# A router's one-hot tables turned so that tiles lie innermost, in 16 bits, with the lane table built in two wide instructions

## The chip, the cores and the metric

One NeuronCore of one Trainium2 chip runs the whole program. The metric is device time in microseconds (us), from several executions. The profile comes from one further execution.

## The reference

Three stages in float32: a gated linear attention, a top-1 mixture of experts over its output, and a feed-forward block. Cut to what matters here:

```
x = attention(q, k, v, a_re, a_im)            # 3072 tokens, width 384
xn = x / (norm(x) + 1e-6); en = expert_emb / (norm(expert_emb) + 1e-6)
logits = xn @ en.T / tau                      # 3072 x 8
expert_idx = argmax(logits, axis=1)
gate_w = softmax(logits)[arange(N), expert_idx]
for e in range(8):
    mask = expert_idx == e
    out[mask] = gate_w[mask] * (relu(x[mask] @ w1[e]) @ w2[e])
y = maximum(maximum(out @ c1, out @ c2), out @ c3) @ c_out
```

## The kernel before, in words

The tokens are 24 tiles of 128 (NI = 24 tiles, 128 lanes in the partitions), the experts are E = 8. The kernel sorts the tokens by expert into at most 31 tiles of 128 rows, each of one expert; with one spare that is NG = 32 columns in the router's tables.

**Attention** (`gated_attention`) works on 24 blocks in 12 pairs. A written-out software pipeline of 15 rounds sets the order on every engine: a round's front half prepares the gates of pair f, its middle finishes those of pair f-1, its back half multiplies with those of pair f-2. In the front half DVE clamps `are` (L458), ACT takes the logarithm and the inverse (L275, L277), POOL multiplies `tan <- aim, rinv` (L353), DVE squares it (L477), ACT and DVE go on to `logr` and `phi` (L302), PE sums them along time (L603, L607), ACT rounds the phase to whole turns (L252) and DVE takes the fraction (L437). Every queue is in program order. With each token tile DVE writes its eight logits into `raw_logits` (L395).

**Numbers.** Before POOL enters its loop of rounds it calls `Router.number` (call on L336), which fills tables of small numbers that the router compares with later. Its helper `numbers` (L702 to L704) makes one table with an `iota` in int32 and a `tensor_copy` that converts; each instruction waits for the one before it. The tables are `io_e` (expert numbers, 24 x 8), `io_p` (lane numbers, 128), `io_g` (tile numbers, 32), `io_i` (24 x 32), and three small ones.

**Routing** is the head of `experts` (L1129 to L1171 on DVE, L991 to L1003 on PE). DVE finds each token's expert and a one-hot of it (`onehot`), PE counts and ranks with two matmuls of ones, and DVE works out `slot`, the row that each token takes in the sorted order. `slot` is split into a tile number `hi` and a lane `lo`. To turn the map round (from slot to token) DVE builds `hi_hot` (is this tile number g), `hi_val` (the same times the token's tile, and times its row), and `lo_hot` (is this lane m). PE then adds up 24 matmuls, `lo_hot` of tile i as weights and `hi_val` of tile i as moving data, into `psM` (L1001). DVE turns that into row numbers (`slot_gather`, L1165 and L1166), POOL gathers rows by them (L931), and PE starts on the first expert tile (L946, then L957). `lo_hot` is made by 24 instructions, and each sixth one releases six matmuls (`SPAN = 6`):

```
for i in range(NI):
    ins = dve.tensor_scalar(lo_hot[:, i], io_p[:], lo[:, i:i + 1], None, ALU.is_equal)
    if i % SPAN == SPAN - 1:
        ins.then_inc(spans, 1)
```

**Experts and feed-forward** follow, both led by PE. Behind the copy of the first expert tile DVE does the softmax's arithmetic on all logits (`shift_logits`, L1118 to L1127), and behind the second the sum (L1114).

Of the kernel before, what the change touches and what calls it, by code (L numbers as in the profile page):

```python
# [15 lines left out]
P = 128  # L16
# [16 lines left out]
def gated_attention(nc, q, k, v, a_re, a_im, emb, tau, x_rows, ident, router, flag, xo, x_out, load_weights):  # L33
# [35 lines left out]
    with ExitStack() as ctx:  # L69
# [289 lines left out]
        def _(dve):  # L359
# [305 lines left out]
class Router:  # L665


    def __init__(self, nc, ctx, tokens, tiles, experts, width):
        def sb(name, shape, dt=F32):
            return ctx.enter_context(nc.sbuf_tensor(name, shape, dt))  # L670

        def sem(name):
            return ctx.enter_context(nc.semaphore(name))

        NI, NG, E = tokens // P, tiles + 1, experts
        self.tokens = tokens
# [5 lines left out]
        self.io_e, self.io_p, self.io_g = sb("io_e", [P, NI, E]), sb("io_p", [P, P], BF16), sb("io_g", [P, NG])  # L682
        self.io_i = sb("tile_less_tiles", [P, NI, NG], BF16)
        self.io_0, self.io_q, self.io_gp = sb("io_0", [P, 1]), sb("io_q", [P, 1]), sb("io_gp", [P, NG])
        self.follows, self.rounds = sb("follows", [P, E, NI]), sb("rounds", [P, E])
        self.links = sem("number_chain")

    def number(self, pool, zeroed):
        NI, E = self.raw.shape[1:]
# [16 lines left out]
        numbers(self.io_e[:].rearrange("p i e -> p (i e)"), [[0, NI], [1, E]], 0, 0, NI * E)  # L706
        numbers(self.io_p[:], [[1, P]], 0, 0, P)
        numbers(self.io_g[:], [[1, NG]], 0, 0, NG)
        numbers(self.io_i[:].rearrange("p i g -> p (i g)"), [[1, NI], [0, NG]], -NI, 0, NI * NG)
        numbers(self.io_0[:], [[0, 1]], 0, 1, 1)  # L710
        numbers(self.io_q[:], [[0, 1]], self.tokens, 1, 1)
        numbers(self.io_gp[:], [[P, NG]], 0, 0, NG)


def logits_of_rows(nc, x_rows, ident, router):
# [6 lines left out]
    NI, E = router.raw.shape[1:]  # L722
# [6 lines left out]
    with ExitStack() as ctx:  # L729
# [32 lines left out]
        def _(act):  # L762
# [13 lines left out]
            act.activation(router.raw[:].rearrange("p i e -> p (i e)"), psL, ACT.Copy)  # L776
# [27 lines left out]
def experts(nc, x_rows, x_out, y_rows, w1, w2, staged, parts, ident, slots, router, then_load):  # L804
# [12 lines left out]
    SPAN = 6  # L817
    io_e, io_p, io_g, io_i, io_0, io_q, io_gp = (router.io_e, router.io_p, router.io_g, router.io_i, router.io_0,
                                                 router.io_q, router.io_gp)

    with ExitStack() as ctx:
        def sb(name, shape, dt=F32):
            return ctx.enter_context(nc.sbuf_tensor(name, shape, dt))
# [4 lines left out]
        t3, best = sb("t3", [P, NI, E]), sb("best", [P, NI])  # L828
        onehot, incl = sb("onehot", [P, E, NI], BF16), sb("incl", [P, E, NI], BF16)
        place = sb("place", [P, E, NI])  # L830
        slot, hi, lo, off_lo = (sb(n, [P, NI]) for n in ("slot", "hi", "lo", "row_less_lo"))
# [12 lines left out]
        lg, ex = sb("lg", [P, NI, E]), sb("ex", [P, NI, E])  # L844
# [95 lines left out]
        def _(pe):  # L940
# [127 lines left out]
        def _(dve):  # L1068
# [22 lines left out]
            def step(g, r):  # L1091
# [26 lines left out]
            def shift_logits():  # L1118
# [3 lines left out]
                link(dve.tensor_reduce(mx[:], router.raw[:], AX.X, ALU.max))  # L1122
                for op, by, src in ((ALU.subtract, mx, router.raw), (ALU.mult, n2, lg)):
                    ins = dve.tensor_tensor(lg[:], src[:], by[:].unsqueeze(2).to_broadcast([P, NI, E]), op)
# [5 lines left out]
            link(dve.tensor_reduce(best[:], router.raw[:], AX.X, ALU.max))  # L1130
            link(dve.tensor_tensor(t3[:], router.raw[:], wide(best[:], E), ALU.is_ge))
# [472 lines left out]
def gated_moe_kernel(nc, q, k, v, a_re, a_im, emb, tau, w1, w2, c1, c2, c3, c_out, out):  # L1604
# [8 lines left out]
    with ExitStack() as ctx:  # L1613
# [35 lines left out]
        with ExitStack() as routing:  # L1649
# [10 lines left out]
            with ExitStack() as split:  # L1660
# [17 lines left out]
                experts(nc, x_rows, x_out, y_rows, w1, w2, staged, parts, ident, slots, router, ffn_weights)  # L1678
# [24 lines left out]
```

## Time and profile before

| | us |
|---|---|
| runs | 950.46, 952.75, 952.81 |
| median | 952.75 |
| profiled execution, its own time | 953.12 |
| its span | 951.4 |
| PE busy | 844.9 (89%) |
| DVE busy | 483.7 (51%) |
| ACT busy | 372.8 (39%) |
| POOL busy | 121.9 (13%) |

The profiled execution took 953.12 us, of which 951.4 us are the span of the core's instructions and 1.7 us lie around it. The attention fills about the first 295 us, the routing the next 20, the experts go on to about 628 us, and the feed-forward block takes the rest.

### The profile page before, as it was taken

How to read it: one execution, taken by the hardware profiler on the slowest of the kernel's cores; microseconds unless marked ns; L12 is line 12 of the kernel's file. 1: busy time of each engine (PE TensorE's matmuls, PEld its weight loads, DVE VectorE, ACT ScalarE, POOL GpSimd, SP SyncE). 2: the span in 40 equal slices, each digit the busy share in tenths (PEclk: the TensorE clock that was granted, in tenths of full speed). 3: DMA queues.
4: the chain of work that ended last, by engine and by line, in shares of the span. 5: the costliest groups of instructions: out<-in, count | busy, mean ns of one | idle time of the engine just before them, and what ended most of it. 6: DMA issues, size and time to landing. Idle time of an engine off the chain costs nothing. (4 is left out here: it accounts for less than half of the span.)

```text
span 951.4 us, 15427 instructions
## 1 busy us (share of the span) xinstructions
PE 844.9 (89%) x5232; PEld 742.8 (78%) x5233; DVE 483.7 (51%) x755; ACT 372.8 (39%) x583; POOL 121.9 (13%) x182
## 2 busy tenths in 40 slices
PE   1487989999883699999999999939999999999996
PEld 0376878888782589999999999828888888888886
DVE  4678788788666656445544533234333333333322
ACT  5777767777753424432443222142211111111110
POOL 4100111121010222122222221100000000000000
PEclk9699999899997799999999999959999999999999
DMA  8545555556540365144243410020101010100000
GB/s 175 112 89 103 119 107 101 110 108 155 172 118 19 95 245 181 37 181 167 66 171 126 133 49 28 26 75 1 34 17 50 18 50 17 50 8 25 8 25 34
DMA packets 171874, 80.96 MB, mean 85 GB/s; under 512 B 146292, under 2 KB 164604, under 8 KB 171816
## 3 DMA queue, kind: packets, MB, share of 16 engines
q1 hardware_dynamic: 167848, 68.00, 27.1%
q0 software_dynamic: 3968, 12.19, 3.8%
q8 instruction: 36, 0.59, 0.3%
q14 instruction: 22, 0.18, 0.1%
HBM read 64.38 MB, written 15.77 MB: 84 GB/s over the span
## 5 line engine op out<-in xcount | busy, mean ns | idle before, releaser
L1501 PE MATMUL fbank<-yT,wc 128*128 128x512 f32 x972 | 228.8, 394 | 1.4 <-DVE yT L1551 1.4
L1501 PEld LDWEIGHTS fbank<-yT,wc 128*128 128x128 f32 x972 | 182.5, 189 | 39.7 <-DVE yT L1551 1.8
L957 PE MATMUL ebank<-w_part,xT 128*128 x558 | 137.6, 400 | 2.0 <-DVE xT L1085 1.4
L986 PE MATMUL ebank<-w_part,hidT 128*128 x744 | 134.3, 336 | 2.8 <-DVE hidT L1096 2.8
L986 PEld LDWEIGHTS ebank<-w_part,hidT 128*128 128x128 f32 x744 | 129.7, 188 | 5.9 <-issue 3.4
L957 PEld LDWEIGHTS ebank<-w_part,xT 128*128 128x128 f32 x558 | 103.8, 190 | 23.8 <-issue 2.6
L1042 ACT ACTIVATE hidT<-ebank 128x512 fp32r<-128x512 f32 x62 | 33.7, 596 | 154.2 <-PE ebank L971 154.1
L1487 PE MATMUL fbank<-wo,hm 128*128 128x384 f32 x432 | 79.8, 337 | 4.4 <-DVE hm L1555 2.2
L1487 PEld LDWEIGHTS fbank<-wo,hm 128*128 128x128 f32 x432 | 75.8, 188 | 7.3 <-DVE ob L1578 3.1
L1530 ACT ACTIVATE top<-fbank 128x512 f32<-128x512 f32 x36 | 21.5, 598 | 147.8 <-PE fbank L1501 147.8
L1562 DVE TENSOR_TENSOR top<-fbank,top 128x512 f32<-128x512 f32 x36 | 24.9, 691 | 102.0 <-PE fbank L1501 102.0
L551 PE MATMUL bank<-QT,KT 96*128 96x128 f32 x384 | 57.9, 296 | 20.5 <-DVE score L364 19.3
L551 PEld LDWEIGHTS bank<-QT,KT 96*128 96x128 f32 x384 | 49.4, 201 | 27.5 <-ACT QT L235 16.7
L1109 DVE COPY yb<-ebank 128x384 f32<-128x384 f32 x31 | 17.2, 556 | 85.1 <-PE ebank L986 85.1
L1080 DVE TENSOR_TENSOR w_part<-wbuf,w_part x14 | 46.9, 3352 | 11.5 <-ACT w_part L1027 11.5
L1565 DVE TENSOR_TENSOR top<-fbank,top 128x512 f32<-128x512 f32 x36 | 24.9, 692 | 47.2 <-PE fbank L1501 47.2
L1519 ACT ACTIVATE yT<-fbank 128x512 fp32r<-128x512 f32 x18 | 10.8, 599 | 93.3 <-PE fbank L1475 93.3
L1089 DVE TENSOR_SCALAR hid<-ebank 128x512 f32<-128x512 f32 x31 | 21.4, 689 | 47.9 <-PE ebank L957 47.9
L1096 DVE TENSOR_TENSOR hidT<-ebank,hidT 128x512 fp32r<-128x512 f32 x62 | 39.9, 684 | 11.5 <-ACT hidT L1042 11.2
L1578 DVE TENSOR_SCALAR ob<-fbank,token_gate 128x384 f32<-128x384 f32 x24 | 14.8, 618 | 53.9 <-PE fbank L1487 53.9
L603 PE MATMUL bank<-phi,causal_turn 128*128 128x384 f32 x48 | 24.0, 586 | 17.2 <-ACT phi L302 17.2
L1027 ACT ACTIVATE w_part<-wbuf x14 | 39.0, 2786 | 0.0
(207 smaller groups left out, 1237.7 us busy)
## 6 DMA issues: line engine op xcount, KB each, us to landing
wbuf<-in_moe_w_dram SPq DMA_DIRECT2D x16, 1536.0 KB, 7.6
are<-in_a_re_dram SPq DMA_DIRECT2D x24, 192.0 KB, 3.4
aim<-in_a_im_dram SPq DMA_DIRECT2D x24, 192.0 KB, 3.6
qt<-in_q_dram SPq DMA_DIRECT2D x24, 192.0 KB, 3.6
kt<-in_k_dram SPq DMA_DIRECT2D x24, 192.0 KB, 3.7
vt<-in_v_dram SPq DMA_DIRECT2D x24, 192.0 KB, 3.6
x_rows<-xo SPq DMA_DIRECT2D x24, 192.0 KB, 2.5
yt<-y_rows SPq DMA_DIRECT2D x6, 768.0 KB, 4.6
```

Source lines behind the costliest of these rows:

```text
L551: ins = pe.matmul(psS[:, h], KT[:, n % 2, h0 + h], QT[:, n % 2, h0 + h], start=True, stop=True)
L603: pe.matmul(psT, causal_turn[:], phi[:, u], start=True, stop=True).then_inc(th_made, 1)
L957: ins = pe.matmul(psH[b][:], xT[x_part][:, p, k], w1s[w_part][:, bass.ds(half, 1), k, b * BANK:(b + 1) * BANK].rearrange("p a f -> p (a f) ...
L986: ins = pe.matmul(psY, hidT[h_part][:, c], w2s[w_part][:, bass.ds(half, 1), c].rearrange("p a d -> p (a d)"), start=n + c == 0, stop=n == ...
L1027: act.activation(half_of(parts[HI], n), half_of(stage, n), ACT.Copy).then_inc(done, 1)
L1042: act.activation(hidT[HI][:, b * CB:(b + 1) * CB], psHT[b], ACT.Copy).then_inc(hT_hi, 1)
L1080: dve.tensor_tensor(half_of(parts[LO], n), half_of(stage, n), half_of(parts[HI], n), ALU.subtract).then_inc(done, 1)
L1096: dve.tensor_tensor(hidT[LO][:, b * CB:(b + 1) * CB], psHT[b], hidT[HI][:, b * CB:(b + 1) * CB], ALU.subtract).then_inc(hT_lo, 1)
L1487: ins = pe.matmul(psO, hm[a][:, p, f, t * P:(t + 1) * P], wo[b][:, f], start=n + f == 0, stop=n == 2 and f == FC - 1)
L1501: ins = pe.matmul(psU[f % 2][j][:], wc[a][:, j, k, f * P:(f + 1) * P], yT[b][:, p, k], start=n + k == 0, stop=n == 2 and k == KD - 1)
L1562: dve.tensor_tensor(top[:, f % 2], psU[f % 2][1][:], top[:, f % 2], ALU.max).then_inc(u_two, 1)
L1565: dve.tensor_tensor(top[:, f % 2], psU[f % 2][2][:], top[:, f % 2], ALU.max).then_inc(u_max, 1)
```

## The change

Every table of the router with a tile index gets that index innermost: `raw_logits`, `io_e`, `t3`, `lg` and `ex` go from [tile, expert] to [expert, tile], `hi_hot`, `hi_val` and `io_i` from [tile, tile number] to [tile number, tile], and `lo_hot` from [tile, lane] to [lane, tile]. `hi` and `lo` are written as bf16 (`hi_b`, `lo_b`), as is `row_less_lo`. The lane numbers become a full table of 128 x 24 in bf16 (`lane_numbers`), the tile numbers one of 32 x 24 (`tile_numbers`). `lo_hot` is made by two instructions of 12 tiles each, and the matmuls read it and `hi_val` with a step of 24 elements. The buffer `yb` of the experts is now the attention's `xo`.

```
-        self.raw, self.ss = sb("raw_logits", [P, NI, E]), sb("ss", [P, NI])
+        self.raw, self.ss = sb("raw_logits", [P, E, NI]), sb("ss", [P, NI])
...
-        self.io_i = sb("tile_less_tiles", [P, NI, NG], BF16)
+        self.io_p, self.io_gi = sb("lane_numbers", [P, P, NI], BF16), sb("tile_numbers", [P, NG, NI], BF16)
+        self.io_i = sb("tile_less_tiles", [P, NG, NI], BF16)
...
-        numbers(self.io_p[:], [[1, P]], 0, 0, P)
+        lanes = self.io_p[:].rearrange("p m i -> p (m i)")
+        for part in range(P // NG):
+            numbers(lanes[:, part * NG * NI:(part + 1) * NG * NI], [[1, NG], [0, NI]], part * NG, 0, NI * NG)
...
+        numbers(self.io_gi[:].rearrange("p g i -> p (g i)"), [[1, NG], [0, NI]], 0, 0, NI * NG)
...
-                dve.tensor_reduce(router.raw[:, i], psX[:, :, D2:D2 + E].rearrange("p a e -> p e a"), AX.X,
+                dve.tensor_reduce(router.raw[:, :, i], psX[:, :, D2:D2 + E].rearrange("p a e -> p e a"), AX.X,
...
-    SPAN = 6
+    SPAN = NI // 2
...
-        lo_hot = sb("lo_hot", [P, NI, P], BF16)
-        hi_hot, hi_val = sb("hi_hot", [P, NI, NG], BF16), sb("hi_val", [P, NI, 2, NG], BF16)
+        lo_hot = sb("lo_hot", [P, P, NI], BF16)
+        hi_hot, hi_val = sb("hi_hot", [P, NG, NI], BF16), sb("hi_val", [P, 2, NG, NI], BF16)
...
-        yb = sb("yb", [P, 2, DM])
+        yb = xo
...
-                ins = pe.matmul(psM, lo_hot[:, i], hi_val[:, i].rearrange("p a g -> p (a g)"), start=i == 0,
+                ins = pe.matmul(psM, lo_hot[:, :, i], hi_val[:, :, :, i].rearrange("p a g -> p (a g)"), start=i == 0,
...
-            link(dve.tensor_reduce(best[:], router.raw[:], AX.X, ALU.max))
+            link(dve.tensor_reduce(best[:], router.raw[:].rearrange("p e i -> p i e"), AX.X, ALU.max))
...
-            link(dve.tensor_reduce(best[:], t3[:], AX.X, ALU.min))
-            dve.tensor_tensor(onehot[:].rearrange("p e i -> p i e"), t3[:], wide(best[:], E), ALU.is_equal
+            link(dve.tensor_reduce(best[:], t3[:].rearrange("p e i -> p i e"), AX.X, ALU.min))
+            dve.tensor_tensor(onehot[:], t3[:], inner(best[:], E), ALU.is_equal
...
-            link(dve.tensor_tensor(hi_hot[:], inner(io_g[:], NI), wide(hi[:], NG), ALU.is_equal))
-            dve.tensor_tensor(hi_val[:, :, 0], hi_hot[:], io_i[:], ALU.mult)
-            dve.tensor_tensor(hi_val[:, :, 1], hi_hot[:], wide(off_lo[:], NG), ALU.mult)
-            for i in range(NI):
-                ins = dve.tensor_scalar(lo_hot[:, i], io_p[:], lo[:, i:i + 1], None, ALU.is_equal)
-                if i % SPAN == SPAN - 1:
-                    ins.then_inc(spans, 1)
+            link(dve.tensor_tensor(hi_hot[:], io_gi[:], inner(hi_b[:], NG), ALU.is_equal))
+            dve.tensor_tensor(hi_val[:, 0], hi_hot[:], io_i[:], ALU.mult)
+            dve.tensor_tensor(hi_val[:, 1], hi_hot[:], inner(off_lo[:], NG), ALU.mult)
+            for i in range(0, NI, SPAN):
+                dve.tensor_tensor(lo_hot[:, :, i:i + SPAN], io_p[:, :, i:i + SPAN], inner(lo_b[:, i:i + SPAN], P),
+                                  ALU.is_equal).then_inc(spans, 1)
```

`wide(t, n)` repeats each element of t n times along a new innermost axis, `inner(t, n)` repeats the whole row n times along a new outer axis. The two reductions of `shift_logits` and of the softmax's sum read `raw_logits` and `ex` across the experts in the same way as the one of `best`.

**On POOL,** in `Router.number`, ahead of its first `tan`. Before:

```order
L703 IOTA iota_i 128x192
L704 CAST io_e<-iota_i 128x192
L703 IOTA iota_i 128x128
L704 CAST io_p<-iota_i 128x128
L703 IOTA iota_i 128x32
L704 CAST io_g<-iota_i 128x32
L703 IOTA iota_i 128x768
L704 CAST tile_less_tiles<-iota_i 128x768
```

and in the changed kernel, from the last of its four pairs for `lane_numbers`:

```order
L704 IOTA iota_i 128x768
L705 CAST lane_numbers<-iota_i 128x768
L704 IOTA iota_i 128x32
L705 CAST io_g<-iota_i 128x32
L704 IOTA iota_i 128x768
L705 CAST tile_numbers<-iota_i 128x768
L704 IOTA iota_i 128x768
L705 CAST tile_less_tiles<-iota_i 128x768
```

The pair of 128 elements for `io_p` is gone, and five pairs of 768 have come in, four for `lane_numbers`, which stand between `io_e` and `io_g`, and one for `tile_numbers`; all stand ahead of the loop of rounds.

**On DVE,** in the routing, from the split of `slot` to the row numbers. Before:

```order
L1154 SCALAR_TENSOR_TENSOR lo<-hi,slot 128x24
L1155 TENSOR_SCALAR row_less_lo<-lo,io 128x24
L1156 TENSOR_TENSOR hi_hot<-io_g,hi 128x768
L1157 TENSOR_TENSOR hi_val<-hi_hot,tile_less_tiles 128x24x32
L1158 TENSOR_TENSOR hi_val<-hi_hot,row_less_lo 128x24x32
L1160 TENSOR_SCALAR lo_hot<-io_p,lo 128x128 x24
L1165 TENSOR_SCALAR sl<-ebank,io_q 128x32
```

and in the changed kernel:

```order
L1159 SCALAR_TENSOR_TENSOR lo_b<-hi_b,slot 128x24
L1160 TENSOR_SCALAR row_less_lo<-lo_b,io 128x24
L1161 TENSOR_TENSOR hi_hot<-tile_numbers,hi_b 128x768
L1162 TENSOR_TENSOR hi_val<-hi_hot,tile_less_tiles 128x768
L1163 TENSOR_TENSOR hi_val<-hi_hot,row_less_lo 128x768
L1165 TENSOR_TENSOR lo_hot<-lane_numbers,lo_b 128x128x12 x2
L1169 TENSOR_SCALAR sl<-ebank,io_q 128x32
```

Twenty-four instructions of 128 elements have become two of 1536; nothing else has changed its place.

## Rows read from the trace of the kernel before

**Rows 1.** Timeline of POOL, 0 to 40 us: start, duration, engine, line, operation, [idle before]:

```profile
5.54 0.23 POOL L703 IOTA iota_i<- 128x128 int32 x1
...
6.20 0.15 POOL L703 IOTA iota_i<- 128x32 int32 x1
...
6.69 0.84 POOL L703 IOTA iota_i<- 128x768 int32 x1
7.60 0.82 POOL L704 CAST tile_less_tiles<-iota_i 128x768 bf16<-128x768 int32 x1
8.49 0.42 POOL L703 IOTA iota_i<- 128x1 int32 x1
...
10.35 0.21 POOL L704 CAST io_gp<-iota_i 128x32 f32<-128x32 int32 x1
11.68 1.80 POOL L353 TENSOR_TENSOR tan<-aim,rinv 128x768 f32<-128x768 f32 x1 [1.11 <-ACT rinv L277]
```

**Rows 2.** Timeline of all engines, 0 to 52 us: the first round behind `tan`:

```profile
13.51 0.96 DVE L477 CUSTOM_DVE_ANT_0 tsq<-tan 128x768 f32<-128x768 f32 x1 [1.76 <-POOL tan L353]
...
21.79 0.55 DVE L437 SCALAR_TENSOR_TENSOR frac<-turn,bank 128x384 f32<-128x384 f32 x1 [3.49 <-ACT turn L252]
22.26 0.55 DVE L458 TENSOR_SCALAR are<-are 128x768 f32<-128x768 f32 x1
```

**Rows 3.** Busy time by stretch: each engine's busy us, PEclk, DMA share, GB/s:

```profile
12.00:19.00 7.00, 0.00 (x0) 0.00 (x0) 2.88 (x4) 3.43 (x4) 1.48 (x1) 1.00 1.10 220
```

**Rows 4.** Timeline of all engines, 288 to 328 us: the routing:

```profile
296.49 0.35 DVE L1130 TENSOR_REDUCE best<-raw_logits 128x24 f32<-128x192 f32 x1 [2.17 <-issue]
...
296.88 0.36 DVE L1131 TENSOR_TENSOR t<-raw_logits,best 128x192 f32<-128x192 f32 x1
...
298.05 1.04 DVE L1134 TENSOR_TENSOR onehot<-t,best 128x192 bf16<-128x192 f32 x1
...
299.93 0.22 PE L994 MATMUL ebank<-incl,ones_m 128*128 128x8 bf16 x1
...
301.57 0.62 DVE L1150 TENSOR_REDUCE slot<-place 128x24 f32<-128x192 f32 x1
...
303.02 0.95 DVE L1156 TENSOR_TENSOR hi_hot<-io_g,hi 128x768 bf16<-128x768 f32 x1
304.01 0.56 DVE L1157 TENSOR_TENSOR hi_val<-hi_hot,tile_less_tiles 128x768 bf16<-128x768 bf16 x1
304.48 0.95 DVE L1158 TENSOR_TENSOR hi_val<-hi_hot,row_less_lo 128x768 bf16<-128x768 bf16 x1
305.35 3.98 DVE L1160 TENSOR_SCALAR lo_hot<-io_p,lo 128x128 bf16<-128x128 bf16 x24
...
309.39 0.50 PE L1001 MATMUL ebank<-hi_val,lo_hot 128*128 128x64 bf16 x6 [0.47 <-DVE lo_hot L1160]
309.93 0.25 DVE L1165 TENSOR_SCALAR sl<-ebank,io_q 128x32 f32<-128x32 f32 x1 [0.60 <-PE ebank L1001]
...
311.39 1.19 POOL L931 DMA_INDIRECT xg<-x_rows,slot_gather  x1 [45.60 <-DVE slot_gather L1166]
...
314.74 0.88 PE L946 MATMUL ebank<-ident,xg 128*128 128x128 f32 x3 [4.84 <-DMA xg<-x_rows,slot_gather]
```

**Rows 5.** Instructions of line 1001: least, median and greatest duration in ns:

```profile
L1001 PE MATMUL ebank<-hi_val,lo_hot x24: 233/242/242, 306.5 to 309.7; 128*128 128x64 bf16 x24
```

**Rows 6.** Busy time by stretch, the routing and the first gather (columns as in rows 3):

```profile
298.00:317.00 19.00, 3.41 (x30) 2.17 (x30) 16.04 (x50) 5.41 (x3) 4.96 (x3) 0.50 0.07 17
```

**Rows 7.** Timeline of all engines, 329 to 352 us: softmax arithmetic behind the first expert tile:

```profile
338.86 0.35 DVE L1122 TENSOR_REDUCE mx_g<-raw_logits 128x24 f32<-128x192 f32 x1
...
340.30 1.29 DVE L1096 TENSOR_TENSOR hidT<-ebank,hidT 128x512 fp32r<-128x512 f32 x2 [0.30 <-issue]
...
341.29 4.43 PE L986 MATMUL ebank<-w_part,hidT 128*128 x24 [1.55 <-DVE hidT L1096]
```

**Rows 8.** Instructions of line 395, the logits of one tile: duration in ns:

```profile
L395 DVE TENSOR_REDUCE raw_logits<-bank x24: 173/179/184, 66.1 to 294.1; 128x8 f32<-128x32 f32 x24
```

More of the change, by code:

```diff
@@ L688, in number @@
     def number(self, pool, zeroed):
-        NI, E = self.raw.shape[1:]
+        E, NI = self.raw.shape[1:]
         NG = self.io_g.shape[1]
@@ L704, in numbers @@
             return link(pool.tensor_copy(dst, self.iota[:, 0:n]))
-        numbers(self.io_e[:].rearrange("p i e -> p (i e)"), [[0, NI], [1, E]], 0, 0, NI * E)
-        numbers(self.io_p[:], [[1, P]], 0, 0, P)
+        numbers(self.io_e[:].rearrange("p e i -> p (e i)"), [[1, E], [0, NI]], 0, 0, NI * E)
+        lanes = self.io_p[:].rearrange("p m i -> p (m i)")
+        for part in range(P // NG):
+            numbers(lanes[:, part * NG * NI:(part + 1) * NG * NI], [[1, NG], [0, NI]], part * NG, 0, NI * NG)
         numbers(self.io_g[:], [[1, NG]], 0, 0, NG)
-        numbers(self.io_i[:].rearrange("p i g -> p (i g)"), [[1, NI], [0, NG]], -NI, 0, NI * NG)
+        numbers(self.io_gi[:].rearrange("p g i -> p (g i)"), [[1, NG], [0, NI]], 0, 0, NI * NG)
+        numbers(self.io_i[:].rearrange("p g i -> p (g i)"), [[0, NG], [1, NI]], -NI, 0, NI * NG)
         numbers(self.io_0[:], [[0, 1]], 0, 1, 1)
@@ L721, in logits_of_rows @@
     NTOK = router.tokens
-    NI, E = router.raw.shape[1:]
+    E, NI = router.raw.shape[1:]
     DM = router.en.shape[1]
@@ L775, in _ @@
             act.wait_ge(logits_made, NI)
-            act.activation(router.raw[:].rearrange("p i e -> p (i e)"), psL, ACT.Copy)
+            act.activation(router.raw[:].rearrange("p e i -> p i e"), psL.rearrange("p (i e) -> p i e", e=E), ACT.Copy)
         @block.tensor
@@ L801, in load_expert, with experts @@
     eng.dma_start(wbuf2[:, e % 2], w2[e].rearrange("(c p) d -> p c d", p=P)).then_inc(s_w2[e % 2], 16)
-def experts(nc, x_rows, x_out, y_rows, w1, w2, staged, parts, ident, slots, router, then_load):
+def experts(nc, x_rows, x_out, y_rows, w1, w2, staged, parts, ident, slots, router, xo, then_load):
     E, DM, F = w1.shape
@@ L816, in experts @@
     NI, NG = router.ss.shape[1], slots.gather.shape[1]
-    SPAN = 6
-    io_e, io_p, io_g, io_i, io_0, io_q, io_gp = (router.io_e, router.io_p, router.io_g, router.io_i, router.io_0,
-                                                 router.io_q, router.io_gp)
+    SPAN = NI // 2
+    io_e, io_p, io_g, io_gi, io_i, io_0, io_q, io_gp = (router.io_e, router.io_p, router.io_g, router.io_gi,
+                                                        router.io_i, router.io_0, router.io_q, router.io_gp)
     with ExitStack() as ctx:
@@ L826, in sem @@
             return ctx.enter_context(nc.semaphore(name))
-        t3, best = sb("t3", [P, NI, E]), sb("best", [P, NI])
+        t3, best = sb("t3", [P, E, NI]), sb("best", [P, NI])
         onehot, incl = sb("onehot", [P, E, NI], BF16), sb("incl", [P, E, NI], BF16)
         place = sb("place", [P, E, NI])
-        slot, hi, lo, off_lo = (sb(n, [P, NI]) for n in ("slot", "hi", "lo", "row_less_lo"))
+        slot, hi = sb("slot", [P, NI]), sb("hi", [P, NI])
+        hi_b, lo_b, off_lo = (sb(n, [P, NI], BF16) for n in ("hi_b", "lo_b", "row_less_lo"))
         nt, end = sb("nt", [P, E]), sb("end", [P, E + 1])
-        lo_hot = sb("lo_hot", [P, NI, P], BF16)
-        hi_hot, hi_val = sb("hi_hot", [P, NI, NG], BF16), sb("hi_val", [P, NI, 2, NG], BF16)
+        lo_hot = sb("lo_hot", [P, P, NI], BF16)
+        hi_hot, hi_val = sb("hi_hot", [P, NG, NI], BF16), sb("hi_val", [P, 2, NG, NI], BF16)
         sl, is_pad = sb("sl", [P, NG]), sb("is_pad", [P, NG])
@@ L1113, in step @@
                     dve.wait_ge(exps, 1)
-                    link(dve.tensor_reduce(sm[:], ex[:], AX.X, ALU.add))
+                    link(dve.tensor_reduce(sm[:], ex[:].rearrange("p e i -> p i e"), AX.X, ALU.add))
                     link(dve.tensor_scalar(sm[:], sm[:], 1e-9, None, ALU.add))
@@ L1121, in shift_logits @@
                 link(dve.tensor_scalar(n2[:], n2[:], router.tau_r[:], None, ALU.mult))
-                link(dve.tensor_reduce(mx[:], router.raw[:], AX.X, ALU.max))
+                link(dve.tensor_reduce(mx[:], router.raw[:].rearrange("p e i -> p i e"), AX.X, ALU.max))
                 for op, by, src in ((ALU.subtract, mx, router.raw), (ALU.mult, n2, lg)):
-                    ins = dve.tensor_tensor(lg[:], src[:], by[:].unsqueeze(2).to_broadcast([P, NI, E]), op)
+                    ins = dve.tensor_tensor(lg[:], src[:], inner(by[:], E), op)
                     if op is ALU.subtract:
@@ L1129, in _ @@
             dve.memset(end[:, 0:1], 0.0)
-            link(dve.tensor_reduce(best[:], router.raw[:], AX.X, ALU.max))
-            link(dve.tensor_tensor(t3[:], router.raw[:], wide(best[:], E), ALU.is_ge))
+            link(dve.tensor_reduce(best[:], router.raw[:].rearrange("p e i -> p i e"), AX.X, ALU.max))
+            link(dve.tensor_tensor(t3[:], router.raw[:], inner(best[:], E), ALU.is_ge))
             link(dve.scalar_tensor_tensor(t3[:], t3[:], -float(E), io_e[:], ALU.mult, ALU.add))
-            link(dve.tensor_reduce(best[:], t3[:], AX.X, ALU.min))
-            dve.tensor_tensor(onehot[:].rearrange("p e i -> p i e"), t3[:], wide(best[:], E), ALU.is_equal
+            link(dve.tensor_reduce(best[:], t3[:].rearrange("p e i -> p i e"), AX.X, ALU.min))
+            dve.tensor_tensor(onehot[:], t3[:], inner(best[:], E), ALU.is_equal
                               ).then_inc(hot, 1)
@@ L1676, in ffn_weights @@
                         sp.dma_start(stage[j], w.rearrange("(k p) f -> p k f", p=P)).then_inc(s_c[j], 16)
-                experts(nc, x_rows, x_out, y_rows, w1, w2, staged, parts, ident, slots, router, ffn_weights)
+                experts(nc, x_rows, x_out, y_rows, w1, w2, staged, parts, ident, slots, router, xo, ffn_weights)
         ffn(nc, y_rows, out, stage, s_c, ident, slots.gate)
```

10 lines of the change are left out of this document (5 added, 5 removed).

## The prediction

> **What bounds the kernel now.** The last two thirds are the matmuls of the experts and the feed-forward block, and the chain that ended last is almost only PE there; the change leaves them as they are. What it touches lies in three places where PE waits, so I read the timelines of those. The first is the very start. POOL fills the router's tables one instruction after the other until 10.35 + 0.21 = 10.56 us, is idle for 1.11 us, and takes `tan` at 11.68 [rows 1]. Everything of the first round hangs on that `tan`: DVE waits 1.76 us for it, later DVE waits 3.49 us for ACT's turns, which come out of it, and DVE clamps the second round's `are` with no idle time behind the fraction at 21.79 [rows 2]. The second place is the routing, 296.49 to 311.39 us, one chain on DVE with PE and POOL waiting: POOL's first gather had waited 45.60 us, and PE's first expert tile waits for that gather [rows 4]. The third is the softmax arithmetic behind the first expert tile, where PE waits 1.55 us for a DVE instruction that stands behind it [rows 7].
>
> **POOL's tables.** A pair of `iota` and conversion over 768 elements takes 8.49 - 6.69 = 1.80 us, the pair over 128 takes 6.20 - 5.54 = 0.66 us [rows 1]. Five of the first kind come in and one of the second goes: 5 x 1.80 - 0.66 = 8.34 us. The chain then ends at 10.56 + 8.34 = 18.90, and with the 0.07 us between two linked instructions (7.60 + 0.82 to 8.49) `tan` starts at 18.97 in place of 11.68: **+7.29 us**, since only 1.1 us of idle time was there to take it. I put all of it on the path. The waits listed for the attention hold no transfer but one of 0.3 us, the inputs of the first pairs are asked for before the `tan`, and every later round is behind the first in every queue. The instructions of POOL itself run beside DVE work that now waits anyway. Bounds: the new patterns could be 10% cheaper or dearer, +6.4 to +8.2.
>
> **DVE's part of the routing.**
> The two reductions for `best` read contiguously now at 0.35 us (L1130). The new ones step over 24 elements, as L1150 does at 0.62: 2 x 0.27 = +0.54. `onehot` (L1134) costs 1.04 us because its 2-byte results are written with a step; written in order it is like L1131, 0.36: -0.68. `hi_hot` and the second `hi_val` take 0.95 us, the first `hi_val`, same size, takes 0.56 [rows 4]. What sets them apart is an fp32 input or an input whose innermost step is 0; both go, so 2 x -0.39 = -0.78. Sum **-0.92 us**. The small instructions on `hi`, `lo` and `row_less_lo` stay at their fixed cost whatever the type.
>
> The Trainium skill bears on the two: "Vector Engine (DVE) Microarchitecture Reference", section 5.1, has two-source operations run two elements a cycle when all tensors are 16-bit with unit innermost step, and has a row read again and again keep that rate; L1157 agrees for the types, and no row here shows the repeated row.
>
> **The lane table and the 24 matmuls.** Today 4.54 us pass from the first of 24 instructions (305.35) to the end of the last matmul (309.89) [rows 4]. At two elements a cycle 768 more elements cost another 0.39 us, so 1536 take 0.56 + 0.39 = 0.95 us, and the second starts 0.86 behind the first (instructions overlap by 0.09, as 304.01 and 304.48 show); DVE is done 1.81 us in, where it now needs 3.98. How much of that arrives depends on PE. Its matmuls now follow each other at (0.50 - 0.24) / 5 = 0.052 us [rows 4, 5], which is 64 columns at 1.2 GHz: the clock granted here is 0.50 [rows 6], after PE had been idle, and 128 weight columns hide behind that. In the changed kernel both operands are 2-byte elements at a step of 48 bytes, of which the trace has almost nothing. The bounds:
> - Nothing is lost: first release at 0.95 + 0.06, the last twelve after 1.81 + 0.06 + 11 x 0.052 + 0.24 = 2.68 us, -1.86.
> - L994 is the one matmul with such a step, on 8 moving columns. It takes 0.22 us; from L1001's 0.24 less 56 columns at 0.83 ns it should take 0.19. 0.03 us over 8 columns is near 4 ns each, or 64 x 4.4 = 0.28 us a matmul: 0.95 + 0.06 + 23 x 0.28 + 0.24 = 7.7, **+3.2**. The difference is that of two rounded rows, so it is an end and not a value.
> - DVE's stepped read costs (618 - 351) / 192, from L1150 and L1130, some 1.39 ns more an element. On top of 0.83 ns that is 2.22 ns a column and 0.142 us a matmul: 0.95 + 0.06 + 23 x 0.142 + 0.24 = 4.52, **-0.02 us**.
>
> I take the last, the best measured price of a stepped read here, and keep both ends. Then PE, not DVE, is what the row numbers wait for, and the gain of the two wide instructions is used up.
>
> A rule of the skill that speaks against the change stands beside this: "SBUF — State Buffer", in its note on cachelines, says that an access that crosses to a new 16-byte line pays a penalty, so that stepping is free up to eight bf16 elements. By that rule all 24 matmuls pay, and the sum lies at the heavier cases and not at the free one. L1150 against L1130 agrees for DVE; of PE only L994 hints at it.
>
> **The rest.** The maximum in `shift_logits` (L1122) gets the stepped read, +0.27, with PE waiting behind it [rows 7]; the softmax's sum does as well, hidden behind a copy on ACT. Writing eight logits a tile with a step (now 179 ns [rows 8]) may cost nothing, or up to the 3.5 ns an element that L1134 paid over L1131: 0 to 0.7 us over 24 tiles. I take 1.39 ns, 24 x 8 of them, **+0.27**. `yb` in the place of `xo` costs nothing: its last readers are the stores that POOL waits for before any gather. Later work moves as a block.
>
> **Sum.** +7.29 - 0.92 - 0.02 + 0.27 + 0.27 = +6.89. Against the profiled execution, 953.12, that is 960.0 us. The median of the runs stands 0.37 below the profiled one, so I predict **959.6 us**, slower.
>
> **Rivals.**
> *PE reads with a step for free* (27%). For it: at 1.2 GHz the array asks for a column only every 0.83 ns, and the weights hide well. Against it: L994. The leg gives -1.86 in place of -0.02: **957.8 us**.
> *PE pays heavily* (15%): 4.4 ns a moving column, or weights fetched column by column, 128 x 2.22 = 0.28 us. The rows of L994 are for it, their smallness against. +3.2 in place of -0.02: **962.8 us**.
> *The wide instructions stay at one element a cycle* (10%), for the repeated row or the rows of 12: `hi_hot` and `hi_val` lose 0.78 us of gain. `lo_hot` takes 0.95 + 0.80 = 1.75 each, so the matmuls end at 1.75 + 0.06 + 3.27 + 0.24 = 5.32, +0.80 over my value: **961.2 us**. L1157 is against it.
> *The start's delay is swallowed* (8%), the one case that ends on the other side. For it: the transfer engines were full between 12 and 19 us [rows 3], and if the second round really waited for inputs that come at fixed times, POOL's tables would be free. Against it: DVE starts that round without any idle time [rows 2]. With all 7.29 swallowed and PE free of a penalty the change is 6.89 - 7.29 - 1.84 = -2.2: **950.5 us**. It decides only if over 4 of the 7.3 us vanish; then the result is no longer slower by what can be told.
>
> **How the numbers follow.** The likeliest case has 40%. About 0.3% (2.9 us) can be told from no change. All cases but the last lie above 955.6: slower 0.92. The last lies mostly within 0.3%: same 0.06, and faster 0.02. The range goes from 1.3 us below the free-read case, as the runs scatter by over 2 us and POOL's pairs by 0.9, to just above the heavy one: 956.5 to 963.2.
>
> **What would show it.** Right: POOL's first `tan` near 19.0 us and DVE's second `are` near 29.5; the first `best` 7 to 8 us later than 296.49; `hi_hot` at 0.56 us; two `lo_hot` of 0.95; 24 matmuls spaced by 0.14 us; from `best` to the first gather 14.0 us in place of 14.9. Wrong: a `tan` under 17 us, a second round that starts within 3 us of 22.26, or matmuls spaced by 0.05 or by over 0.25 us.

## The result and the profile after

The changed kernel is slower: a median of 961.11 us in 7 runs (958.12 to 964.49), against 952.81 us for the kernel before in 7 runs beside it (950.46 to 957.35). The ratio is 1.0071, with a 95% interval of 1.0051 to 1.0091. The forecast was 959.6 us. The profiled execution took 964.49 us, the longest of the seven, with a span of 962.8; that it lies 3.4 us over the median has a reason that is read below. One run of a variant (the late tables), 1454.7 us at a granted clock of 0.557 where its other runs show 0.95 to 0.96, is left out of that variant's ratio.

POOL's timeline of the changed kernel, at the start:

```profile
5.48 0.86 POOL L704 IOTA iota_i<- 128x768 int32 x1
6.41 0.84 POOL L705 CAST lane_numbers<-iota_i 128x768 bf16<-128x768 int32 x1
...
8.29 1.06 POOL L705 CAST lane_numbers<-iota_i 128x768 bf16<-128x768 int32 x1
...
13.31 0.15 POOL L704 IOTA iota_i<- 128x32 int32 x1
...
17.46 0.13 POOL L704 IOTA iota_i<- 128x1 int32 x1
...
18.59 0.21 POOL L705 CAST io_gp<-iota_i 128x32 f32<-128x32 int32 x1
18.89 1.80 POOL L353 TENSOR_TENSOR tan<-aim,rinv 128x768 f32<-128x768 f32 x1
```

The row of `tan` has lost its bracket of idle time: POOL is now late itself, where it had waited 1.11 us for ACT [rows 1]. It starts at 18.89 in place of 11.68, +7.21 us. DVE's timeline carries that on unshortened:

```profile
20.72 0.96 DVE L477 CUSTOM_DVE_ANT_0 tsq<-tan 128x768 f32<-128x768 f32 x1 [8.04 <-POOL tan L353]
...
29.00 0.55 DVE L437 SCALAR_TENSOR_TENSOR frac<-turn,bank 128x384 f32<-128x384 f32 x1 [3.48 <-ACT turn L252]
29.47 0.55 DVE L458 TENSOR_SCALAR are<-are 128x768 f32<-128x768 f32 x1
```

DVE waits 8.04 us for `tan` where it had waited 1.76, and starts the second round at 29.47 in place of 22.26 [rows 2]: again +7.21. POOL's next three `tan` still carry the same difference: 32.08, 49.28 and 69.33 in place of 24.86, 42.07 and 62.11. From the round after that it wanders between 6.4 and 8.0 us, which is read at the second profile of the kernel before. Now the routing, in the timeline of all engines:

```profile
304.43 0.62 DVE L1135 TENSOR_REDUCE best<-raw_logits 128x24 f32<-128x192 f32 x1
...
305.86 0.61 DVE L1138 TENSOR_REDUCE best<-t 128x24 f32<-128x192 f32 x1
306.51 0.36 DVE L1139 TENSOR_TENSOR onehot<-t,best 128x192 bf16<-128x192 f32 x1
...
310.84 0.55 DVE L1161 TENSOR_TENSOR hi_hot<-tile_numbers,hi_b 128x768 bf16<-128x768 bf16 x1
311.43 0.56 DVE L1162 TENSOR_TENSOR hi_val<-hi_hot,tile_less_tiles 128x768 bf16<-128x768 bf16 x1
311.91 0.55 DVE L1163 TENSOR_TENSOR hi_val<-hi_hot,row_less_lo 128x768 bf16<-128x768 bf16 x1
312.38 1.82 DVE L1165 TENSOR_TENSOR lo_hot<-lane_numbers,lo_b 128x1536 bf16<-128x1536 bf16 x2
...
313.39 3.05 PE L1006 MATMUL ebank<-hi_val,lo_hot 128*128 128x64 bf16 x24 [5.24 <-DVE lo_hot L1165]
316.48 0.25 DVE L1169 TENSOR_SCALAR sl<-ebank,io_q 128x32 f32<-128x32 f32 x1 [2.27 <-PE ebank L1006]
...
317.92 1.19 POOL L936 DMA_INDIRECT xg<-x_rows,slot_gather  x1 [44.21 <-DVE slot_gather L1170]
```

Against [rows 4]: the two reductions went from 0.35 to 0.62 and 0.61, `onehot` from 1.04 to 0.36, `hi_hot` and the second `hi_val` from 0.95 to 0.55. DVE needs 312.38 - 304.43 = 7.95 us up to the first `lo_hot`, where it needed 8.86. The two wide instructions are done in 1.82 us. But DVE then sits idle for 2.27 us, where it had waited 0.60: the 24 matmuls no longer come in four bursts, each over before the next is released; they run as one block that outlasts DVE. From the first `lo_hot` to the end of the last matmul 313.39 + 3.05 - 312.38 = 4.06 us pass, where there were 4.54; this stretch is called the leg below. From the first `best` to POOL's first gather it is 13.49 us, where it was 14.90.

The first `best` itself stands at 304.43, +7.94 and not +7.21. The writing of the logits at a step does not explain that. It costs 2 ns a tile in the list of line 395 (the median was 179 ns [rows 8]):

```profile
L395 DVE TENSOR_REDUCE raw_logits<-bank x24: 176/181/188, 72.5 to 302.1; 128x8 f32<-128x32 f32 x24
```

Last, the timeline behind the first expert tile:

```profile
346.52 0.62 DVE L1127 TENSOR_REDUCE mx_g<-raw_logits 128x24 f32<-128x192 f32 x1
...
348.23 1.29 DVE L1101 TENSOR_TENSOR hidT<-ebank,hidT 128x512 fp32r<-128x512 f32 x2 [0.31 <-issue]
...
349.23 5.99 PE L991 MATMUL ebank<-w_part,hidT 128*128 x24 [1.80 <-DVE hidT L1101]
```

PE waits 1.80 us, where it waited 1.55 [rows 7]: the stepped read of `mx_g` arrives there. The 24 matmuls behind it take 5.99 us in place of 4.43, and that goes with the clock, as the busy time by stretch shows (after the engines' busy us comes the granted clock; in the kernel before it was 1.00 over these matmuls):

```profile
349.20:355.30 6.10, 6.07 (x27) 6.04 (x28) 1.43 (x4) 0.00 (x0) 0.00 (x0) 0.72 1.01 385
...
944.00:947.40 3.40, 3.40 (x12) 2.96 (x10) 0.00 (x0) 0.00 (x0) 0.00 (x0) 0.52 0.00 0
```

0.72 is a mean of 1.00 and 0.50, the two levels of 2.4 and 1.2 GHz. The second row lies near the end of the feed-forward block, where the difference to the kernel before grows once more, from 9.94 to 11.41 us by the copies into `ob`.

### The profile page after: what moved, and what is told of

Read it like the earlier page. It is cut to its first block and busy times, and to the rows that moved or that the text cites. A ratio compares the mean times of both kernels' runs of the same rounds, so it can differ in the third digit from the quotient of the medians.

```text
span 962.8 us, 15413 instructions
## 1 busy us (share of the span) xinstructions
PE 854.7 (89%) x5232; PEld 751.3 (78%) x5233; DVE 482.8 (50%) x733; ACT 372.9 (39%) x583; POOL 130.9 (14%) x190
## 5 line engine op out<-in xcount | busy, mean ns | idle before, releaser
L1534 ACT ACTIVATE top<-fbank 128x512 f32<-128x512 f32 x36 | 21.5, 598 | 147.8 <-PE fbank L1505 147.8
L1114 DVE COPY xo<-ebank 128x384 f32<-128x384 f32 x31 | 17.3, 557 | 86.6 <-PE ebank L991 86.6
```

## The experiments

The experiments ask two things: whether the time is lost by POOL's tables ahead of the first `tan`, and whether the routing's gain is held back by PE's stepped reads. The ratios compare each kernel with runs of the kernel before on the same chip, whose medians there were 954.69 to 955.85 us. A kernel for which one time is given was run once.

**The new tables behind the first `tan`.** From the changed kernel:

```
             numbers(self.io_gp[:], [[P, NG]], 0, 0, NG)
+            self.numbers = numbers
+
+    def number_later(self):
...
                     pool.tensor_tensor(tan[:], aim[:, f % 2], rinv[:], ALU.mult).then_inc(tan_done, 1)
+                if it == 0:
+                    router.number_later()
```

`number_later` holds the four lane pairs and the tile pair, unaltered.

> The changed kernel with its five new pairs of 768 elements moved behind the first tan, into the 11.4 us in which POOL waits for the second inverse. Theory (the 7.2 us that the first tan came later are on the path, and everything behind moves as a block): the first tan is back near 11.7 us, the second stays at 24.9, the first best comes near 296.5 to 297.3, and from there to POOL's first gather 13.5 us as in the changed kernel, against 14.9 before. The time is 1 to 2 us under the kernel before, about 951, and 7 to 10 under the changed kernel. Rival (the attention would have lost the time anyway, by the new way in which the logits are written or by something else in it): best stays beyond 300 us and the time at 957 or more.

The median is 953.57 us, the ratio to the kernel before 0.9970 (0.9953 to 0.9986). The timeline of POOL:

```profile
11.36 1.80 POOL L353 TENSOR_TENSOR tan<-aim,rinv 128x768 f32<-128x768 f32 x1 [1.57 <-ACT rinv L277]
13.11 0.87 POOL L706 IOTA iota_i<- 128x768 int32 x1
...
21.49 0.82 POOL L707 CAST tile_numbers<-iota_i 128x768 bf16<-128x768 int32 x1
24.63 1.80 POOL L353 TENSOR_TENSOR tan<-aim,rinv 128x768 f32<-128x768 f32 x1 [2.31 <-ACT rinv L277]
```

The same ten instructions fit into the gap between the first and the second `tan` and 2.31 us of it are left. The first `best` came at 295.20, over 1 us earlier than expected, and the gather 13.49 us behind it. The median lies 2.3 us under the 955.85 of the kernel before. So the place of five pairs in POOL's queue decides whether the change costs time. That it then gains any is not as sure: the four kernels with late tables that were timed often came to 0.9969, 0.9970, 0.9996 and 0.9999.

**The delay alone.** From the kernel before:

```
         numbers(self.io_p[:], [[1, P]], 0, 0, P)
+        for part in range(5):
+            numbers(self.unused[:], [[1, NG], [0, NI]], part, 0, NI * NG)
```

> The kernel before with five more pairs of iota and conversion over 768 elements ahead of the first tan, whose results nobody reads; it keeps the old pair of 128. Theory: 9.0 us more work less 1.1 us of idle time, the first tan near 19.6, +7.9 us there, and +7 to +9 us in the whole, about 960.5. Rival (the delay is swallowed by the attention's later rounds): under +3 us.

`tan` started at 19.43, +7.75, DVE's second round at 30.02, +7.76, and the first `best` at 304.69, +8.20. The median was 960.91 us; on this chip the kernel before had 955.85, and the ratio is 1.0058 (1.0042 to 1.0075), which is 4.0 to 7.2 us. That is slower as expected, and not swallowed; but it is less than the 7.75 us that the start shows. The two profiles have no place where the difference is given back: this execution took 961.69 us, 8.57 more than the profiled one of the kernel before. But that one, at 953.12, lies 2.7 us under the median of the kernel before on this chip. What differs between executions is read below, at the second profile of the kernel before.

**What a stepped read costs PE.** Behind the 24 matmuls of the map, in the late-tables kernel, eight groups of 24 more into a PSUM range that is written again before it is read. The code is shortened here; `flat` reads the same number of elements one after the other from the same buffers, so not the same values:

```
+for again in range(2):
+    for i in range(NI): pe.matmul(psY[:, 0:64], flat_lo(i), flat_hi(i), ...)
+    for i in range(NI): pe.matmul(psY[:, 0:64], flat_lo(i), hi_val[:, :, :, i], ...)
+    for i in range(NI): pe.matmul(psY[:, 0:64], lo_hot[:, :, i], flat_hi(i), ...)
+    for i in range(NI): pe.matmul(psY[:, 0:64], lo_hot[:, :, i], hi_val[:, :, :, i], ...)
```

> The late-tables kernel with 8 x 24 more matmuls of 128 x 64 behind the map, into a PSUM range that nothing reads before it is written again: both operands contiguous, then only the moving one at a step of 48 bytes, then only the weights, then both; and all four groups once more. Theory A (the moving columns pay): a matmul takes about 0.052 us with both contiguous, about 0.12 with the moving operand stepped, 0.05 to 0.06 with only the weights stepped, 0.12 with both. Theory B (the weights pay, 128 columns): 0.052, 0.052, 0.12, 0.12. Theory C (each pays and the two add up): 0.052, about 0.09, about 0.09, 0.12. If the price is a memory access in ns and not a clock of PE, the second four groups, at the higher granted clock, show the same 0.12 us.

PE's timeline; the four groups are L1020, L1023, L1026 and L1029, and the last row is the first group once more:

```profile
310.14 1.46 PE L1020 MATMUL ebank<-hi_val,lo_hot 128*128 128x64 bf16 x24
311.41 2.90 PE L1023 MATMUL ebank<-hi_val,lo_hot 128*128 128x64 bf16 x24
314.13 1.82 PE L1026 MATMUL ebank<-hi_val,lo_hot 128*128 128x64 bf16 x24
315.76 3.02 PE L1029 MATMUL ebank<-hi_val,lo_hot 128*128 128x64 bf16 x24
318.60 1.46 PE L1020 MATMUL ebank<-hi_val,lo_hot 128*128 128x64 bf16 x24
```

From one group's start to the next, over 24: 0.053 us a matmul with both operands contiguous, 0.113 with the moving one stepped, 0.068 with the weights stepped, 0.118 with both. That is theory A, but for the weights, which cost 15 ns where it had 8 at most. The moving column costs 0.113 / 64 = 1.77 ns in place of 0.83. The second four groups gave the same, but the clock granted to them was again 0.50, so that whether the price is one in ns or in clocks stays open:

```profile
311.40:314.10 2.70, 2.70 (x28) 2.70 (x26) 2.63 (x4) 0.00 (x0) 1.99 (x2) 0.50 0.14 31
...
319.90:322.60 2.70, 2.70 (x28) 2.70 (x26) 0.00 (x0) 0.00 (x0) 0.00 (x0) 0.50 0.10 35
```

The loading of the weights runs beside the matmuls, on the row PEld (least, median and greatest ns):

```profile
L1020 PEld LDWEIGHTS ebank<-hi_val,lo_hot x48: 123/130/133, 310.0 to 319.8; 128*128 128x128 bf16 x48
L1026 PEld LDWEIGHTS ebank<-hi_val,lo_hot x48: 148/177/191, 314.0 to 324.1; 128*128 128x128 bf16 x48
```

So a load of stepped weights took 177 ns in place of 130 in the median (150 where the moving operand is stepped too), and the spacing of the matmuls grew by 15. The run took 969.83 us, with the groups in the path of the first expert tile.

**The change once more.** No edit.

> The changed kernel once more, unaltered, for a second profile of the same instructions. Theory (the 0.7 us in the attention, the 1.6 us in the second expert tile and the 1.5 us in the last matmuls by which the profiled execution lies over the sum are stretches of granted clock 0.50 that fall where they happen to fall): the tan at 18.9, the 13.5 us from best to the gather and the durations of all DVE instructions come out within 0.1 us, while those three places differ by 1 us and more. Rival (they belong to the change): the same three surpluses stand in the same places.

959.00 us. `tan` at +7.24 to its place before; best to gather 13.24; but the first `best` at +6.47 in place of +7.94, the tile after it without the 1.56 us, and the last matmuls without the 1.47. The three surpluses are not the change's. The routing's 0.25 us between 13.49 and 13.24 are in the wait for the counting matmul, 0.55 us in the one profile and 0.29 in the other. That wait differs between profiles of one kernel (0.50 and 0.29 in the kernel before), so a time from `best` to the gather is compared below with the one that has the same wait.

**Six narrower instructions.** From the late-tables kernel:

```
-    SPAN = NI // 2
+    SPAN = NI // 6
```

> The late-tables kernel with the lane table made in six instructions of 4 tiles (512 elements) in place of two of 12. Theory (behind the wide instructions PE is the bound, at 0.118 us a matmul, and the first release counts): DVE is done 0.3 us later or about as before, but the first matmul starts 0.5 us earlier, so 3.5 us pass from the first of the six to the end of the last matmul, against 4.0 with two; best to gather 12.9 to 13.1 us in place of 13.5. Rival (DVE bounds this leg): no gain, or a loss of the 0.3 us. The time: 0.5 us is under what the runs can tell from the late-tables kernel; 0.3 to 0.5% under the kernel before.

Timeline:

```profile
306.43 2.10 DVE L1172 TENSOR_TENSOR lo_hot<-lane_numbers,lo_b 128x512 bf16<-128x512 bf16 x6
...
306.90 3.04 PE L1013 MATMUL ebank<-hi_val,lo_hot 128*128 128x64 bf16 x24 [4.70 <-DVE lo_hot L1172]
```

DVE takes 0.28 us longer, and yet the leg shrinks to 306.90 + 3.04 - 306.43 = 3.51 us from 4.06: only the first release counts, since PE is busy from there on. Best to gather is 12.71 us, with a wait of 0.29, against 13.24. The ratio was 0.9999 (0.9986 to 1.0012), where 0.3 to 0.5% less had been expected: half a microsecond gained there does not show in the time, and neither does the 0.3% of the late tables, which stand in this kernel too.

**32 bits again.** From the late-tables kernel:

```
-        hi_b, lo_b, off_lo = (sb(n, [P, NI], BF16) for n in ("hi_b", "lo_b", "row_less_lo"))
+        hi_b, lo_b, off_lo = (sb(n, [P, NI]) for n in ("hi_b", "lo_b", "row_less_lo"))
```

> The late-tables kernel with hi_b, lo_b and row_less_lo in fp32, everything else the same. Theory (two elements a cycle need all operands in 16 bits): hi_hot and the second hi_val back at 0.95 us from 0.55, each lo_hot instruction at 1.75 us from 0.95, DVE then bounds the matmuls; best to gather 13.5 + 0.8 + about 1.0 = 15.3 us, longer than the 14.9 of the kernel before. Rival (the innermost step of 0 was what cost, not the types): all four stay as they are, 13.5 us.

Timeline:

```profile
300.68 0.95 DVE L1168 TENSOR_TENSOR hi_hot<-tile_numbers,hi_b 128x768 bf16<-128x768 bf16 x1
...
303.01 3.42 DVE L1172 TENSOR_TENSOR lo_hot<-lane_numbers,lo_b 128x1536 bf16<-128x1536 bf16 x2
...
304.82 3.30 PE L1013 MATMUL ebank<-hi_val,lo_hot 128*128 128x64 bf16 x24 [6.84 <-DVE lo_hot L1172]
```

The small operand's type by itself brings the lower rate back: 0.95 in place of 0.55, and 3.42 in place of 1.82. Best to gather is 15.15 us, worse than the 14.67 and 14.90 of two profiles of the kernel before. (The rows print bf16 for an operand that this kernel holds in fp32; the durations tell what was read.) One run, 955.62 us.

**The moving operand contiguous again.** From the late-tables kernel; `tile_numbers` falls away:

```
-        self.io_i = sb("tile_less_tiles", [P, NG, NI], BF16)
+        self.io_i = sb("tile_less_tiles", [P, NI, NG], BF16)
-        hi_hot, hi_val = sb("hi_hot", [P, NG, NI], BF16), sb("hi_val", [P, 2, NG, NI], BF16)
+        hi_hot, hi_val = sb("hi_hot", [P, NI, NG], BF16), sb("hi_val", [P, NI, 2, NG], BF16)
-            link(dve.tensor_tensor(hi_hot[:], io_gi[:], inner(hi_b[:], NG), ALU.is_equal))
+            link(dve.tensor_tensor(hi_hot[:], inner(io_g[:], NI), wide(hi_b[:], NG), ALU.is_equal))
```

> The late-tables kernel with hi_hot, hi_val and tile_less_tiles back in the layout tile by tile: DVE makes hi_hot and the second hi_val at 0.95 us in place of 0.55, and the moving operand of the 24 matmuls is contiguous again, while the weights stay at a step of 48 bytes. Theory (the moving columns pay, 1.8 ns each; the weights hardly): the matmuls follow each other at 0.068 us in place of 0.118, the last ends 0.06 + 12 x 0.068 + 0.2 behind the second lo_hot, 2.9 us from the first of them in place of 4.0; best to gather 13.5 + 0.8 - 1.1 = 13.2 us. Rival (stepped weights pay as much once they must keep up with releases): the leg stays at 4 us and best to gather is 14.3.

Timeline:

```profile
302.30 0.95 DVE L1167 TENSOR_TENSOR hi_hot<-io_g,hi_b 128x768 bf16<-128x768 f32 x1
...
303.76 0.95 DVE L1169 TENSOR_TENSOR hi_val<-hi_hot,row_less_lo 128x768 bf16<-128x768 bf16 x1
304.63 1.82 DVE L1171 TENSOR_TENSOR lo_hot<-lane_numbers,lo_b 128x1536 bf16<-128x1536 bf16 x2
...
305.64 1.91 PE L1012 MATMUL ebank<-hi_val,lo_hot 128*128 128x64 bf16 x24 [6.03 <-DVE lo_hot L1171]
```

The leg is 305.64 + 1.91 - 304.63 = 2.92 us, 1.14 less. DVE pays 0.8 us for that. Best to gather is 12.91 us with a wait of 0.29, against 13.24: undoing half of the new layout is worth 0.3 us in the routing. The second `hi_val` (L1169) has 16-bit operands only, and `row_less_lo` with an innermost step of 0; it takes 0.95 us. So that step by itself brings the lower rate back too, as an operand of 32 bits does. The median was 952.14 us, beside 954.69 of the kernel before: 0.9969 (0.9955 to 0.9984).

**The change beside its variants.** No edit.

> The changed kernel, unaltered, on the same chip as the variants above. Theory: 0.7 to 0.9% over the kernel before, and 0.9 to 1.1% over the late-tables variants. Rival (its slowness belonged to the chip it was measured on): under 0.4% over the kernel before.

A median of 960.55 us in 4 runs, ratio 1.0062 (1.0045 to 1.0079), a little under what was expected but far from the rival. It is 0.9% over the moving-by-tile kernel and 0.6% over the one with six instructions, where 0.9 to 1.1% had been expected. In this profile the second tile's matmuls wait as long, 1.83 us, and take their usual time:

```profile
346.72 4.43 PE L991 MATMUL ebank<-w_part,hidT 128*128 x24 [1.83 <-DVE hidT L1101]
```

**Everything together.** The moving-by-tile kernel with `SPAN = NI // 6`, and:

```
                 if it == 0:
-                    router.number_later()
+                    router.number_first(pool)
+                if it == 1:
+                    router.number_later()
```

`number_first` fills all tables but the lanes, with the constants of the router ahead of them, and `number_later` the lanes.

> The moving-by-tile kernel with the lane table in six instructions of 4 tiles, and with all of POOL's tables behind the first tan (the four pairs for the lanes behind the second): POOL does next to nothing while DVE prepares the expert embedding and the first gates. Theory: the leg from the first lane instruction to the last matmul 2.9 less 0.3 = 2.6 us, best to gather 12.6 us; and, if POOL's tables slow DVE's first instructions (L407 took 0.84 to 1.01 us beside an iota), the first tan near 11.0 in place of 11.4 to 11.7. The time 0.3 to 0.6% under the kernel before. Rival (the start waits for the first gates from HBM, not for DVE): the tan stays at 11.3 or later.

`tan` starts at 10.90, best to gather takes 12.62 us, each as expected. The time does not follow: 954.44 us beside 955.50, ratio 0.9996 (0.9981 to 1.0012). The profile of this execution has the gain up to the first expert tile and loses it there: the first copy out of PSUM is 1.83 us early, the second 0.05 late. Between them stand the matmuls that the first profile of the change had shown at the lower clock, and here again (a granted clock of 0.72 from 338 to 344 us), in PE's timeline:

```profile
339.76 5.99 PE L1004 MATMUL ebank<-w_part,hidT 128*128 x24 [1.85 <-DVE hidT L1114]
```

One profile does not explain a median of 12 runs. The two kernels with six lane instructions came to 0.9999 and 0.9996, the two with two instructions and late tables to 0.9970 and 0.9969, though the routing of the former is 0.3 to 0.5 us shorter. Why is not shown.

**The kernel before with its tables later.** `number_first` as above, which here fills all tables, behind the first `tan`, in the kernel before.

> The kernel before with all of its tables of numbers behind the first tan (6 us earlier POOL is free), nothing else changed. Theory (POOL's tables stand beside DVE's first instructions and slow them): the first tan 0.3 to 0.8 us earlier than 11.68, the time within 0.1% of the kernel before or 0.1% under it. Rival: the tan does not move.

`tan` starts 0.87 us earlier, a little more than expected. DVE's timeline shows why. These rows of the kernel before:

```profile
6.89 0.84 DVE L407 TENSOR_SCALAR en<-em,e 8x384 f32<-8x384 f32 x1
...
9.23 0.54 DVE L458 TENSOR_SCALAR are<-are 128x768 f32<-128x768 f32 x1
```

have become:

```profile
6.88 0.41 DVE L409 TENSOR_SCALAR en<-em,e 8x384 f32<-8x384 f32 x1
...
8.42 0.56 DVE L460 TENSOR_SCALAR are<-are 128x768 f32<-128x768 f32 x1
```

In the time nothing shows: 955.28 beside 955.50 us, ratio 1.0003 (0.9983 to 1.0024).

**The kernel before once more.** No edit.

> The kernel before, unaltered, for a second profile. Theory (the stretches at granted clock 0.50 inside the attention fall differently from one execution to the next): the first tan at 11.7 within 0.05 us, best to gather 14.9 within 0.3 us, but the first best 1 us or more away from 296.49 and up to 4 us later, as the runs of this kernel reach 959. Rival (they stand where they stand): best within 0.3 us of 296.49.

958.43 us, in place of 953.12. `tan` at 11.67 and best to gather 14.67 us, but the first `best` stands at 299.45, 2.96 us later than in the first profile. From the fifth on, a round of the attention, from one `tan` to the next, takes 21.5 us in both profiles where the granted clock is 1.00, 21.5 to 22.2 at 0.92 and 22.5 to 23.4 at 0.85. The same round in each, by stretch, the first profile's first:

```profile
215.15:236.62 21.47, 19.48 (x194) 17.36 (x194) 17.93 (x31) 16.29 (x29) 3.46 (x4) 1.00 0.57 144
...
215.68:238.81 23.13, 21.53 (x183) 19.02 (x183) 17.82 (x30) 16.28 (x29) 4.38 (x3) 0.85 0.63 158
```

The surplus in the last matmuls is there too: from the copy into `ob` before them to the one behind them, 13.35 us at a granted clock of 0.87, where the first profile had 11.80 at 1.00. The changed kernel's first profile had 13.26 there, its second and third 11.80 and 11.82. So two executions of one kernel differ by 5.3 us here, 2.96 of it in the attention and 1.55 in these last matmuls. That is why two profiled executions must not be subtracted as a whole, and it may be why a gain of 1 to 2 us in the routing shows in the time of some kernels and not of others. What makes the clock fall in one execution and not in the other is not shown.

## Why the prediction was right, and where it was off

*POOL's tables.* +7.29 was forecast, +7.21 measured, and at the start all of it was on the path: DVE's second round and POOL's next three `tan` moved by as much. The late-tables kernel, with nothing else changed, came to 0.9970 of the kernel before; on another chip the changed kernel came to 1.0062 and the moving-by-tile kernel, with its pairs behind `tan`, to 0.9969. That the term came out within 0.1 us is in part luck, since two errors cancel. The four lane pairs took (13.31 - 5.48) / 4 = 1.96 us each and not 1.80, 0.63 us more in all. From the first pair of one element to the start of the last conversion it was 18.59 - 17.46 = 1.13 us, where it had been 10.35 - 8.49 = 1.86 [rows 1].

*DVE's part of the routing.* -0.92 forecast, 7.95 - 8.86 = -0.91 measured, each of the four terms within 0.02 us. The experiments with 32 bits and with the moving operand by tile show that 2 x 0.40 us of it need both, operands of 16 bits and no innermost step of 0. By section 5.1 of the Trainium skill's "Vector Engine (DVE) Microarchitecture Reference", a row read again and again keeps two elements a cycle; the trace agrees, 0.55 us for `hi_hot` with its repeated row of `hi_b`. The rival of one element a cycle is out, for the rows of 12 as well: the two `lo_hot` took 1.82 us together, and 3.42 with the 32-bit operand.

*The lane table and the 24 matmuls.* The mechanism was right, the price not. The forecast took DVE's price of a stepped read, 2.22 ns a column, and got 0.142 us a matmul; it is 0.118, of which 0.113 comes with the moving columns alone. So the leg gained 0.48 us where the forecast had 0.02. This term was mis-sized by 0.46 us, since the price of another engine had to stand for PE's. The low end (free) and the high end (0.28, from L994's 8 columns) were both well off. L994's 0.03 us were not the step's at all: the same matmul on 8 stepped columns took 0.19 us, the value without a penalty, in the second profile of the kernel before, and in the moving-by-tile kernel:

```profile
299.24 0.19 PE L1005 MATMUL ebank<-incl,ones_m 128*128 128x8 bf16 x1
```

The forecast also charged only the moving columns, which the separate groups bear out except for 0.015 us. The Trainium skill's page "SBUF — State Buffer", in its note on cachelines, lets an access that crosses to a new 16-byte line pay. The trace agrees for both operands: 64 moving columns at a step add 0.060 us to the spacing, and the load of 128 weight columns at a step takes 177 ns in place of 130. Most of the latter runs beside a matmul, and 0.015 us of it reaches the spacing.

*The logits' stepped write.* +0.27 forecast, and next to nothing measured: 181 ns against 179, so 0.05 us over 24 tiles. This term was wrong: the price of a stepped read in a reduction, 11 ns for eight elements, did not carry over to this write. Why is not shown.

*The softmax.* +0.27 forecast; the wait of PE grew by 1.80 - 1.55 = 0.25 us. (It is 1.40 to 1.60 us in the profiles of kernels with the old layout of the logits and 1.66 to 2.04 with the new one.)

*The sum.* With the measured terms, 7.21 - 0.91 - 0.48 + 0.25 = +6.07 us, or 0.64%, inside the interval of 0.51 to 0.91%, where the forecast had +6.89. The 1.5 us between the forecast of 959.6 and the median of 961.11 test it no closer, since the median of the kernel before was itself 952.81 in one set of runs and up to 955.85 in others. The rest of the profiled difference, 11.4 us by the spans, goes with the clock: a second and a third profile of the same kernel, with spans of 957.3 and 956.8 us, did not repeat it. Of the signs that the prediction named, the spacing of the matmuls (0.118 us, not 0.14) and the time to the first gather (13.49 us, not 14.0) came out lower, and the second and third profile had the first `best` only 6.47 and 6.23 us later, not 7 to 8. The rival of a swallowed delay is out by the first two experiments, with a doubt about size that stays: the delay alone gave 4.0 to 7.2 us in the time and 7.75 at the start. Whether a later start also changes how often the lower clock falls into the attention was not tried.

## What to carry to other kernels

Ask of every table that a change enlarges who fills it, and what stands behind that in the same queue: five pairs that fill constants cost 7.2 us against 1.1 us gained, only because they stood ahead of the first useful instruction of an engine that was 13% busy. When one engine's 24 instructions become two, look for the engine that consumes them, since its first release and its own rate are then the bound; more and smaller pieces shortened that stretch here though they cost the producer more, by an amount too small to show in the time. And choose the layout for each consumer: tiles innermost paid for the weights, where the matmul hardly minds the step, and lost 0.3 us for the moving operand, where it does.

## What the runs showed of the hardware

A stepped moving operand (2-byte elements, 48 bytes apart) costs TensorE 1.77 ns a column at a granted clock of 0.50, against 0.83 ns contiguous; the same step in 128 weight columns adds only 15 ns to the spacing of the matmuls, while the load beside them takes 150 to 177 ns in place of 130. At the higher clock neither was measured.

POOL's table instructions and DVE's small ones come out slower beside each other. L458, 0.54 us in the kernel before, took 1.14 us in the changed kernel beside the lane tables, and L407 fell from 0.84 to 0.41 us when the tables were moved away. A conversion on POOL beside them took 1.06 us in place of 0.84. In the changed kernel:

```profile
9.56 1.14 DVE L458 TENSOR_SCALAR are<-are 128x768 f32<-128x768 f32 x1
```

For PE's 192 extra matmuls of the stepped-read kernel, some 17 us without a pause, the granted clock stayed at 0.50 to the end, which I had not expected.
